# Idle products rearranged ahead of the first expert, and the last expert's rows copied and scattered half by half

## What was changed

Between list 0 and expert 0 the idle products are 6, 1 and 4 ahead of the first three steps of list 1 and 3 ahead of the expert, 14 in all, where they were 4, 3 and 3; the fourth step of list 1 goes behind the transposes. For the last expert, TensorE signals each half of the transposes back; ScalarE copies the first half, VectorE the second, and POOL scatters each half on its own signal.

```diff
+            for h, ready in enumerate((last_og0, last_og1)):
+                pool.wait_ge(ready, 1)
+                pool.indirect_dma_start(out=out, out_offset=bass.IndirectOffsetOnAxis(ap=places_out[:, h:h + 1], axis=0),
+                                        in_=og[:, h, :], in_offset=None).then_inc(scattered, 16)
...
-            store_rows(E - 1, 1)
+            rows_out(E - 1, 1)
+            act.wait_ge(last_row, 1)
+            act.activation(og[:, 0, :], PB[0][0:CH, :], ACT.Copy).then_inc(last_og0, 1)
...
+            dve.wait_ge(scattered, 32 * (E - 1))
+            dve.wait_ge(last_row, 2)
+            dve.tensor_copy(og[:, 1, :], PB[1][0:CH, :]).then_inc(last_og1, 1)
...
-            keep_warm(4)
-            for k in range(AHEAD):
+
+            for k, fill in enumerate((6, 1, 4)):
+                keep_warm(fill)
                 routing(1, k)
-                if k == 1:
-                    keep_warm(3)
             transposes(0, 0, 16)
+            routing(1, 3)
             keep_warm(3)
             expert(0, 0, 16, 2, FIRST)
...
-            back(E - 1)
+            pe.wait_ge(ecs, DT * E)
+            for h in range(2):
+                for d in range(DT):
+                    last = pe.transpose(PB[h][0:CH, d * P:(d + 1) * P], oc[:, d, h * CH:(h + 1) * CH], ident[:])
+                last.then_inc(last_row, 1)
```

More of the change, by code:

```diff
@@ L53 @@
 LISTS = 2 * NT * E
-AHEAD = 4
 STEADY = {4: 6, 6: 7, 11: 8, 13: 9, 18: 10, 28: 11, 36: 12, 46: 13, 48: 14, 54: 15, 56: 16, 61: 17, 63: 18}
@@ L1363, in experts @@
             sem(n) for n in ("asked", "answered", "e_ready", "list_ready", "w1_in0", "w1_in1", "w2_in0", "w2_in1", "gathered0", "gathered1", "xtp", "xts", "ehid", "ehs", "ecol", "ecs", "erow", "ogs", "scattered", "sp_steps", "psteps", "padded"))
-        first_half = sem("first_half")
+        first_half, last_row, last_og0, last_og1 = (sem(n) for n in ("first_half", "last_row", "last_og0", "last_og1"))
         w1_in, w2_in, gathered = (w1_in0, w1_in1), (w2_in0, w2_in1), (gathered0, gathered1)
@@ L1422, in _ @@
             stage(E - 2, 0)
-            scatter(E - 1, 1)
+            for h, ready in enumerate((last_og0, last_og1)):
+                pool.wait_ge(ready, 1)
+                pool.indirect_dma_start(out=out, out_offset=bass.IndirectOffsetOnAxis(ap=places_out[:, h:h + 1], axis=0),
+                                        in_=og[:, h, :], in_offset=None).then_inc(scattered, 16)
         @block.scalar
@@ L1440, in columns, with rows_out @@
                 last.then_inc(xts, 1)
-            def store_rows(s, i):
+            def rows_out(s, i):
                 if past(s, 1):
@@ L1447, in store_rows @@
                 act.activation(places_out[:], idx[i][:, :, 1], ACT.Copy)
+            def store_rows(s, i):
+                rows_out(s, i)
                 act.wait_ge(erow, s + 1)
```

## The program it belongs to

```python
def _moe2_ref(x, w_gate, w1, w2):
    N, D = x.shape                      # 1536, 512
    E = w_gate.shape[1]                 # 8
    cap = N // E                        # 192 tokens per expert
    logits = x @ w_gate
    order = np.argsort(-logits.flatten())
    for idx in order:                   # best pairs first
        tok, e = int(idx) // E, int(idx) % E
        if assigned[tok] >= 0 or counts[e] >= cap:
            continue
        assigned[tok] = e
        counts[e] += 1
    for e in range(E):
        mask = assigned == e
        h = np.maximum(x[mask] @ w1[e], 0.0)      # 512 -> 1024
        out[mask] = h @ w2[e]                     # 1024 -> 512
```

## The kernel as it stood

| what | value |
|---|---|
| time, median of 3 | 805.72 us (805.37 to 805.99) |
| the profiled execution | 804.21 us, span 802.5 us |
| TensorE (PE) busy | 769.9 us, 96% of the span |
| mean granted TensorE clock | 0.974 |
| granted clock in slices 28, 29 and 30 of 40, in tenths | 6, 5, 8 |
| VectorE, ScalarE, POOL busy | 369.3, 378.7, 399.6 us |

### Profiler output for the unedited kernel

How to read it: one execution, slowest core, us unless ns; L and a number is a source line. 1 busy time by engine, 2 the same in 40 slices (tenths; PEclk the granted TensorE clock), 3 DMA queues, 4 the chain that set the end, 5 groups by cost and what they waited for, 6 DMA issues and landing times. The chain is left out here.

```text
span 802.5 us, 13779 instructions
## 1 busy us (share of the span) xinstructions
PE 769.9 (96%) x4596; PEld 701.0 (87%) x4597; DVE 369.3 (46%) x866; ACT 378.7 (47%) x664; POOL 399.6 (50%) x326
## 2 busy tenths in 40 slices
PE   7999999999999999999999999996599999999996
PEld 5898889889888888899999989995399999999995
DVE  7576576566654543332242235224654454454000
ACT  3677767777776654645554564541012222122221
POOL 5577777777776886545655575661100120011111
PEclk9999999999999999999999999996589999999998
DMA  6675776674553000100010010001444744564731
GB/s 159 147 176 129 158 172 144 148 173 114 138 117 123 0 1 0 40 2 0 0 39 0 0 40 1 0 1 39 149 160 152 250 145 146 209 208 164 252 125 40
DMA packets 43692, 81.44 MB, mean 101 GB/s; under 512 B 17176, under 2 KB 17176, under 8 KB 43136
## 3 DMA queue, kind: packets, MB, share of 16 engines
q1 hardware_dynamic: 41440, 74.58, 33.3%
q0 software_dynamic: 2048, 6.29, 2.3%
q10 hardware_dynamic: 160, 0.00, 0.0%
HBM read 54.55 MB, written 6.29 MB: 76 GB/s over the span
## 5 line engine op out<-in xcount | busy, mean ns | idle before, releaser
L312 POOL TENSOR_TENSOR pt_lo<-pt,pt_hi 128x768 fp32r<-128x768 f32 x64 | 117.7, 1845 | 51.6 <-ACT pt_hi L445 44.1
L926 PE MATMUL banks<-xt_hi,split_parts 128*128 128x384 f32 (+1 forms) x512 | 141.3, 337 | 0.5 <-POOL split_parts L950 0.5
L950 POOL TENSOR_TENSOR split_parts<-w_in_sb,split_parts 128x512 fp32r<-128x512 f32 x64 | 84.9, 1326 | 85.6 <-ACT split_parts L943 84.2
L1123 DVE TENSOR_TENSOR h<-relu 128x384 f32<-128x384 f32 x64 | 42.9, 670 | 177.3 <-ACT relu L932 177.2
L1207 PE MATMUL banks<-split_parts,h_hi 128*128 128x512 f32 x384 | 120.6, 395 | 0.2
L438 ACT ACTIVATE pt<-banks 128x768 f32<-128x768 f32 x96 | 78.1, 813 | 65.5 <-PE banks L701 55.8
L559 DVE TENSOR_REDUCE mx<-banks 128x1 f32<-128x768 f32 x96 | 90.4, 956 | 23.6 <-PE banks L728 19.6
L926 PEld LDWEIGHTS banks<-xt_hi,split_parts 128*128 128x128 f32 x512 | 93.5, 188 | 3.5 <-issue 0.9
L1727 PE MATMUL banks<-x_cols,w_in_sb 128*128 128x192 f32 x512 | 94.8, 338 | 0.0
L1741 PE MATMUL banks<-expert_hidden,w_out_sb 128*128 128x192 f32 x512 | 92.2, 332 | 0.0
L954 POOL TENSOR_TENSOR split_parts<-w_out_sb,split_parts 128x512 fp32r<-128x512 f32 x64 | 84.4, 1318 | 13.7 <-ACT split_parts L946 13.7
(11 more groups left out here) (225 smaller groups left out, 1321.9 us busy)
## 6 DMA issues: line engine op xcount, KB each, us to landing
w_in_sb<-in_moe_w SPq DMA_DIRECT2D x8, 2048.0 KB, 9.5
w_out_sb<-in_moe_w SPq DMA_DIRECT2D x8, 2048.0 KB, 8.4
w_in_sb<-in_moe_w_in SPq DMA_DIRECT2D x8, 512.0 KB, 7.1
w_out_sb<-in_moe_w_out SPq DMA_DIRECT2D x8, 512.0 KB, 5.7
w_out_sb<-in_k SPq DMA_DIRECT2D x16, 192.0 KB, 3.9
w_out_sb<-in_q SPq DMA_DIRECT2D x16, 192.0 KB, 4.0
v_raw<-in_v SPq DMA_DIRECT2D x16, 192.0 KB, 3.5
ka<-split_parts SPq DMA_DIRECT2D x16, 192.0 KB, 3.0
```

The costliest lines, as they stand in the source:

```text
L312: pool.tensor_tensor(pt_lo[x % 2][:], pt[j % 2][:], pt_hi[x % 2][:].bitcast(fp32), ALU.subtract).then_inc(los, 1)
L926: last = pe.matmul(PB[i][:, 0:HALF], w_[:, k, :], x_[:, xs], start=n == 0, stop=n == 3 * DT - 1)
L950: pool.tensor_tensor(wil[i], in_view(f), wih[i].bitcast(fp32), ALU.subtract).then_inc(wils, 1)
L1123: dve.tensor_tensor(h32[i][:], r32[i][:], r32[i][:], ALU.mult)
```

## Forecast, written ahead of the run

It took TensorE to bound both places where the change acts. Its sum was 805.7 - 1.0 (end) - 1.75 (clock) + 0.2 (fillers), about 803.2; it predicted 803.4 us, with 8 chances in 10 between 801.9 and 805.0.

## Timing with the edit

Change in run time: -0.48%.

The changed kernel takes 801.37 us (median of 9, 799.23 to 804.09), the kernel before beside it 805.74 us (median of 9, 803.47 to 806.14). The ratio is 0.9952, interval 0.9936 to 0.9968: faster by 3.9 us (2.6 to 5.2); the two medians differ by 4.4 us.

A forecast was written before the change was run, and what follows sets the result against it.

The forecast's parts named there:

- The clock term: TensorE's clock around expert 0's start: rise near 583.2 instead of about 586.7, 3.5 us earlier, worth 1.75 us; likeliest case.
- ahead of the expert one chance in six: TensorE's clock rises before expert 0 starts, worth 2.65 us; about one chance in six.
- No move at all: TensorE's clock rises no earlier around expert 0, leaving 804.9 us; about one chance in three.
- Expert 0 starts where it did: Ahead of expert 0: transposes start right behind the gather, so the expert starts at about 581.4 as before.
- The four fillers more: Ahead of expert 0: added idle products mostly take idle time, at most 0.2 us against the change.
- The end, 1.0 us: Last expert: first half signalled alone and one copy awaited move both POOL scatter issues forward by about 1.0 us.
- Slower, 807.9 us: Around expert 0: clock unmoved, four fillers in the path (1.7 us), list 1's later answer holds TensorE up 1.5 us.

## Looking back

### Why the prediction was wrong on the size

The change is 3.9 us faster (ratio 0.9952, 0.9936 to 0.9968; 801.37 against 805.74 us). The prediction said 803.4 us (its terms add up to 803.2) and gave 801.9 as the low end. It had the direction right and it named both places of the gain, the clock and the end. It had both too small: the front at 1.55 us (1.75 less 0.2 for fillers in the way) where 2.3 us was measured, and the end at 1.0 us where it was 1.5 us.

The main cause: fourteen idle products ahead of the first expert, where there were ten, together with the new order of the steps, make TensorE's clock rise ahead of the expert in most executions. With only this front changed the kernel gained 2.3 us (1.1 to 3.5). With all idle products taken out of the changed kernel it took 804.34 us (ratio 0.9988) and lost 2.9 of the 3.9 us. With the new order and the old ten it took 804.55 us (ratio 0.9997, 0.9986 to 1.0008), so the order alone is not the cause. The mean granted clock tells how many executions are of the better kind: 0.978 or more in 5 of 9 executions of the changed kernel, in 8 of 12 with the front changed alone, in 1 of 51 of the kernel before, and in none of 12 without idle products. With 0.977 as the line it is 7 of 9, 9 of 12, 6 of 51 and none. The mark is rough, as the mean counts half clock anywhere in the kernel: of the traces, the two with a lasting rise ahead of the expert have 0.979 and 0.981, and one at 0.977 had its rise 1.2 us behind the expert's start.

- *The clock term (said: a rise near 583.2, 3.5 us earlier, worth 1.75 us; ahead of the expert one chance in six, worth 2.65 us).* This step failed. It took one trace's rise for the kernel's, and moved it by one amount. (The half clock that it reads off its timeline rows does not stand there, but the busy table of that trace has it: 0.50 in every microsecond from 576 to 586.) Measured, the rise falls elsewhere in each execution. In a late one it comes 4.5 to 7.3 us behind the expert's start (5.25 in the kernel before, 7.3 in the changed kernel's profile), in an early one ahead of it (at 578.2 and 577.2 in two traces with the new front); one trace of the eight lay in between, at 1.2 us. And ahead of the expert is the commoner kind, not one in six. The 2.65 us was no upper limit either, since the prediction let the expert start where it did. Against the trace of the kernel before, an early rise took 2.4 us off the stretch from expert 0's start to the last transposes (212.5 to 210.1 us), and another 0.7 us off the stretch from the first transposes to expert 0's start (2.59 to 1.91 us), as the transposes ahead of the expert also run at full clock (0.86 us instead of 1.52): about 3.0 us. Against the changed kernel's own late execution (213.1 and 2.64 us) it is 3.7 us, near the distance of the two groups of executions with the front changed alone (medians 802.3 and 805.6 us). By the times alone the size is less sure: the 1.55 us that the prediction had for the front lies inside the interval of 1.1 to 3.5 us.
- *No move at all has one chance in three.* By their mean clock (0.974) two of nine executions of the changed kernel have a late rise, so the order of that chance was right; but it belongs to each execution, and the median of many is that of the commoner kind.
- *Expert 0 starts where it did, since the gather bounds the transposes, with 0.2 us lost.* This was nearly right at half clock. In the old kernel the gather landed at about 578.65 and list 1's fourth step stood ahead of the transposes at 578.79, so moving it was worth about 0.1 us. In the changed kernel's trace the transposes started 6.10 us behind the list and not 6.53, but 0.3 us of that is a gather that landed sooner (its second DMA took 3.4 us and not 3.7). In another trace with the new order it took 3.9 us, and the transposes started 6.61 us behind the list. The time shows nothing of the order (ratio 0.9997, 0.9986 to 1.0008).
- *The four fillers more cost at most 0.2 us.* They cost the start of the expert next to nothing: it came 2.64 us behind the transposes with 14 of them, 2.60 with none.
- *The end, 1.0 us.* The copy of one half and the split transposes gave 0.95 us, as said, but the end gave 1.50 us (8.58 to 7.08 us from the first transpose back to the end). The missing 0.5 us is a semaphore increment by POOL between its wait and its first scatter in the old code: the new code does not call `scatter` any more, and so drops `pool.sem_inc(psteps, 1)`. Put back alone, it took the step from copy to scatter from 0.27 to 0.83 us. It stood in the listing, and the gap of 0.82 us stood in the rows, and the prediction carried it over unasked. This term was mis-sized too, and the rows show it more plainly than the clock term. The end changed alone gave 1.2 us (0.3 to 2.1) in time.
- *Slower, 807.9 us.* Nothing of that path was seen. The later answer of list 1's fourth step did not hold TensorE up inside expert 0: in the changed kernel's trace the steps of list 1 there start with no idle time before them.

The terms as measured: 1.5 for the end and 2.3 (1.1 to 3.5) for the front make 3.8 us, against 3.9 (2.6 to 5.2).

The Trainium skill, page "TensorE: Matmul & The Clock Gate", section "Part 1: The HAM clock gate", says that the gate watches activity in a window that is free-running and does not start with the kernel, and that therefore one kernel rises at different points from run to run. The traces here agree: with the same front the rise came 7.3 us behind the expert's start in one trace and 3.4 and 4.1 us ahead of it in two others, and in kernels that are alike up to that point the clock fell anywhere from 0.3 us ahead of the end of the last products before the first list to 2.1 us behind it (549.1 to 552.6 us).

What stays open: whether the fillers need the moved step beside them, and why. With the old order and the new fillers, 6 of 12 executions had a mean clock of 0.978 or more and the ratio was 0.9987 (0.9971 to 1.0003), which excludes neither nothing nor the full 2.3 us. One trace of it shows a rise at 576.5 taken back at 579.9, with a gap of 0.73 us in between and one of 0.26 us just behind; that the gap is the reason is argued, not shown. Nor is it shown why the clock in the changed kernel's profile, with TensorE busy all 9 us from 573 to 582, rose only at 589.4. What makes the gather's second DMA land 3.4 us behind its issue in one trace and 3.9 us in another stays open too.

### What to carry to other kernels

Where a kernel leaves a low-clock stretch, read the rise in several executions and not in one: the mean granted clock of every run sorts them roughly, and filler pays by the share of executions in which the rise comes early. An early rise also shortens what stands ahead of the stretch that was counted, here the transposes (0.86 us instead of 1.52). When a helper is written out by hand for a special case, list what of it is gone: a counter's increment between a wait and a DMA issue on the last path cost 0.5 us. When an instruction starts just behind both a DMA's landing and the step before it in its own queue (here 0.19 us and 0.05 us), moving the step gains only the distance between the two, and a single pair of traces can show more than that if the DMA landed sooner in one of them.

### What the runs showed of the hardware

- The ten old idle products gave nothing that can be seen (with the new end, ratio 0.9985 with them in the old order and 0.9988 without any in the new); fourteen, with the gaps filled, gave 2.9 us. In these runs the effect of filler was not in proportion to its number.
- In one trace the clock rose at 576.5 us and was back at half at 579.9 us, with TensorE idle for no longer than 0.73 us at a time. In another it stayed at 0.50 until 589.4 us although TensorE was busy for all of the 9 us from 573 to 582.
- Some executions have a dip of the clock near the start of the kernel (five of the eight traces; below, the one with the front changed alone: PEclk 0.66 from 10 to 15 us). In these list 0 ends at 573.3 to 573.7 us, in the three others at 572.3 to 572.8: 0.5 to 1.4 us that no part of this change touches.

```profile
10.00:15.00 5.00, 3.51 (x11) 3.03 (x12) 3.35 (x5) 0.00 (x0) 4.29 (x10) 0.66 0.99 228
```

- One semaphore increment by POOL between a wait and an indirect DMA took 0.5 us (0.83 against 0.27 us from copy to issue).
- The second of two indirect DMAs that gather 96 rows each landed 3.4 to 3.9 us behind its issue in the eight traces.
